# A filter and two mixture-of-experts layers: the second layer's routing is replaced by running ranks, the units are widened and the layers are joined

## The chip, the cores and the metric

The kernel runs on one core of one Trainium2 chip. The metric is the device time of one execution in microseconds (us). The kernel before takes 2363.86 us (median of three runs, 2362.45 to 2364.35).

## The reference

Everything is f32. A long convolution (by FFT) of x times v with a filter made by a small network gives the 22912 tokens of 128 features; two top-1 mixture-of-experts layers follow. Each has 8 experts with 1024 hidden features.

```python
def moe(x, w_gate, w1, w2):                 # layer a
    logits = x @ w_gate                     # (22912, 8)
    expert_idx = argmax(logits, axis=1)
    gate_w = softmax(logits)[expert_idx]
    for e in range(8):
        mask = expert_idx == e
        out[mask] = gate_w[mask] * (maximum(x[mask] @ w1[e], 0) @ w2[e])

def moe2(x, w_gate, w_output_gate, w1, w2): # layer b, on the output of layer a
    ...                                     # the same, and each row of out
    out[mask] *= sigmoid(x[mask] @ w_output_gate[:, e])
```

## The kernel before, in words

The kernel is a row of blocks; between two blocks all engines meet at a barrier. The filter, the convolution and the gating of layer a (which writes the gated rows to `token_rows` in HBM) are not touched by the change. Behind them stand four blocks: route a, mixture a, route b, mixture b.

**Routing (`route`).** The tokens of an expert get consecutive slots; each expert's stretch is rounded up to 256 slots. There are 97 pairs of 128-slot tiles. TensorE counts (L833, L834), VectorE scans the counts (L890), derives 8-element columns (L891 to L897), adds and picks each token's slot (L898 to L906), and then 45 steps (49 in route b) build one-hot rows on ScalarE and VectorE (L864, L868, L921, L924), with which TensorE inverts the map (L842): `pick` says for each slot which row to gather. Beside it SP loads all of w1 and w2 (16 DMAs of 512 KB, L815 and L817). ScalarE copies w1 into fp32r "high" parts (L857) and GpSimd subtracts them for the "low" parts (L826).

**Mixture (`mixture`).** A step handles one pair, 256 slots, one expert. GpSimd gathers the rows (L1034), TensorE transposes them (`turn`, L1072), ScalarE and VectorE split x into high and low (L1141, L1191). ScalarE copies the expert's two w1 parts (L1136); VectorE copies w2 high (L1186) and GpSimd (layer a) or VectorE (layer b) makes w2 low (L1010). A product is three matmuls, high by high, high by low and low by high (L1077 to L1079):

```python
pe.matmul(o, w[0], x[0], start=start, stop=False)
pe.matmul(o, w[0], x[1], start=False, stop=False)
return pe.matmul(o, w[1], x[0], start=False, stop=stop)
```

TensorE's order in step i is the first product of pair i into banks 0 to 3 (24 matmuls of 256 columns), `turn` of pair i+1, `turn_rows` of pair i-2, and the second product of pair i-1 (24 matmuls into bank 5). ScalarE takes relu of each bank (L1162), VectorE the rest (L1201); the hidden tile `ht` has two buffers. `turn_rows` turns the output back to rows; in layer a by a matmul with the identity and layer b's gate columns beside it (L1109). For every two pairs of layer a VectorE and ScalarE choose layer b's expert (`choose`, `top1`), and SP stores the rows in slot order (L1023). In layer b GpSimd scatters the rows to the output (L1044). All engines but GpSimd run these steps in a loop; each engine works strictly in its own order and waits on semaphores.

Of the kernel before, what the change touches and what calls it, by code (L numbers as in the profile page):

```python
# [13 lines left out]

# [4 lines left out]
P = 128  # L19
# [19 lines left out]
Q = 2 * T2  # L39
FC = FF // P  # L40
# [3 lines left out]
W = D + 1  # L44
# [4 lines left out]
def dft_tables():  # L49
# [72 lines left out]
def build(nc, xc, vc, post, hw1, hw2, gates, w1a, w2a, w1b, w2b, ctab, btab, out, places, bplaces):  # L122
    ctx = ExitStack()
    with ctx:
# [7 lines left out]
        slot_rows = nc.dram_tensor("slot_rows", (1 + Q * P, W), F32, kind="Internal").ap()  # L132
# [21 lines left out]

        last = Space(nc, nc.sbuf_usable_end - (Q * (2 * E + 4 + 4) + 4 * T2 + 4 * 32))
        member = sb("member", [P, Q, E], BF16, stack=last)
        pick = sb("pick", [P, Q], I32, stack=last)
        dest = sb("dest", [P, Q], stack=last)
        expert_at = sb("expert_at", [P, T2], I32, stack=last)

        w_space = Space(nc, low)
        weights = (w_space.take("w1_parts", [P, 2, E * FF], F32R), w_space.take("w2_whole", [P, E * FF]))

# [387 lines left out]
        for tag, nq, source, target, w1, w2 in (("a", QA, token_rows, slot_rows, w1a, w2a),  # L551
                                                ("b", Q, slot_rows, out, w1b, w2b)):
            route(nc, sem, sb, Space(nc, behind_weights), tag, nq, bank, const, sconst, member, pick, dest,
                  expert_at, weights, w1, w2)
            mixture(nc, sem, sb, Space(nc, behind_weights), tag, bank, weights, const, gate_s, member, pick,
                    dest, expert_at, source, target)
# [75 lines left out]
def gating(nc, sem, sb, stack, bank, big, consts_in, const_dmas, const, gate_s, member, token_rows):  # L632
# [142 lines left out]
def route(nc, sem, sb, stack, tag, nq, bank, const, sconst, member, pick, dest, expert_at, weights, w1, w2):  # L775
# [3 lines left out]

    NE, part = nq * E, nq // 4  # L780
# [16 lines left out]
    slots, mine = (w[:, 0:NE].rearrange("p (q e) -> p q e", e=E) for w in whole[0:2])  # L797
# [12 lines left out]
    with nc.Block() as block:  # L810
# [64 lines left out]
        def _(dve):  # L875
# [37 lines left out]
            if tag == "b":  # L913
                V.scalar_tensor_tensor(cols["value"][:, :], dest[:, :], NOWHERE, const("slot"), ALU.is_lt, ALU.mult)
# [365 lines left out]
```

## Time and profile before

| what | value |
|---|---|
| profiled execution | 2363.83 us |
| its span, first to last instruction | 2361.7 us |
| TensorE busy | 2230.4 us, 94% |
| VectorE busy | 1851.1 us, 78% |
| GpSimd busy | 1638.6 us, 69% |
| ScalarE busy | 1233.8 us, 52% |
| mean granted TensorE clock | 0.95 |
| DMA | 119.44 MB, 51 GB/s |

PE is TensorE's matmuls, PEld its weight loads, DVE VectorE, ACT ScalarE, POOL GpSimd, SP the engine that issues plain DMAs; SPq is SP's queue. A matmul's start is exact, its duration is modelled, so TensorE's pace is read from the distance of starts. An f32 matmul is recorded twice (two records to one instruction), an fp32r matmul once. Busy shares are means over stages.

### The profile page before, as it was taken

To read this page: it belongs to the slowest core of one execution; us is meant where nothing else is said; L and a number is where in the kernel's file an instruction comes from. 1 tells how busy PE (TensorE), PEld (TensorE's weight loads), DVE (VectorE), ACT (ScalarE), POOL (GpSimd) and SP (SyncE) were. 2 spreads that over 40 slices of the span, in tenths; PEclk is the share of its full clock that TensorE was granted. 3 is DMA by queue.
4 is the path that set the end of the run, shared out by engine and by line. 5 is a ranking of instruction groups with operands and counts; after the bars stand their busy time and mean duration, and the time that the engine had idled before them with its cause. 6 is when DMAs were issued, how large, how long until landed. Compare 5 with 4: busy or idle time off the path is not lost. (4 is left out here: it accounts for less than half of the span.)

```text
span 2361.7 us, 55985 instructions
## 1 busy us (share of the span) xinstructions
PE 2230.4 (94%) x15678; PEld 2075.8 (88%) x15678; DVE 1851.1 (78%) x4187; ACT 1233.8 (52%) x2380; POOL 1638.6 (69%) x1677
## 2 busy tenths in 40 slices
PE   7999999999998984899999999995789999999998
PEld 5888888888886984799999999995789999999997
DVE  3888888888887669777777777777977777777775
ACT  2111111111110226877777777774777787878775
POOL 1999999999997123267666676764127777777775
PEclk8999999999999556999999999998899999999999
DMA  3111111111110224011111111114101111111111
GB/s 105 45 53 50 47 53 50 48 52 50 53 50 25 89 111 142 11 38 38 43 40 43 41 40 43 38 43 139 26 15 42 41 42 43 40 42 43 41 42 27
DMA packets 95450, 119.44 MB, mean 51 GB/s; under 512 B 14640, under 2 KB 81203, under 8 KB 95284
## 3 DMA queue, kind: packets, MB, share of 16 engines
q1 hardware_dynamic: 76788, 81.72, 11.5%
q0 software_dynamic: 18624, 37.30, 6.3%
q8 instruction: 13, 0.21, 0.0%
q14 instruction: 25, 0.20, 0.0%
HBM read 82.41 MB, written 37.46 MB: 51 GB/s over the span
## 5 line engine op out<-in xcount | busy, mean ns | idle before, releaser
L322 ACT ACTIVATE uparts<-us 128x540 fp32r<-128x540 f32 x64 | 41.9, 654 | 589.2 <-PE bank L351 463.8
L1044 POOL DMA_INDIRECT out<-orow,idx x194 | 257.2, 1326 | 101.0 <-issue 56.9
L1034 POOL DMA_INDIRECT xg_a<-token_rows,pick x194 | 200.1, 1031 | 161.9 <-issue 109.5
L1010 POOL TENSOR_TENSOR w2s_a<-w_whole,w2s_a 128x1024 fp32r<-128x1024 f32 x97 | 233.6, 2409 | 110.0 <-DVE w2s_a L1186 108.8
L1034 POOL DMA_INDIRECT xg_b<-slot_rows,pick x194 | 190.4, 981 | 147.2 <-SPq L1013 80.9
L1201 DVE SCALAR_TENSOR_TENSOR ht_a<-bank,ht_a 128x512 fp32r<-128x512 f32 x388 | 249.1, 683 | 52.6 <-ACT ht_a L1162 52.6
L1201 DVE SCALAR_TENSOR_TENSOR ht_b<-bank,ht_b 128x512 fp32r<-128x512 f32 x388 | 248.7, 683 | 0.7 <-ACT ht_b L1162 0.6
L414 DVE TENSOR_TENSOR tmp<-bank,consts 90x512 f32<-90x512 f32 (+1 forms) x320 | 197.0, 616 | 51.2 <-POOL yb L498 38.2
L1077 PE MATMUL bank<-ht_a,w2s_a 128*128 128x256 f32 x776 | 228.1, 294 | 0.0
L1077 PE MATMUL bank<-ht_b,w2s_b 128*128 128x256 f32 x776 | 227.2, 293 | 0.0
L497 POOL TENSOR_TENSOR side<-tmp 90x256 f32<-90x256 f32 (+1 forms) x320 | 212.3, 664 | 18.0 <-DVE tmp L416 13.5
L1077 PE MATMUL bank<-xt_a,w1s_a 128*128 128x256 f32 x776 | 220.9, 285 | 2.7 <-DVE xt_a L1191 2.7
L1077 PE MATMUL bank<-xt_b,w1s_b 128*128 128x256 f32 x776 | 220.9, 285 | 2.5 <-DVE dest L1194 2.5
L1079 PE MATMUL bank<-xt_b,w1s_b 128*128 128x256 f32 x776 | 220.8, 284 | 0.0
L1078 PE MATMUL bank<-xt_b,w1s_b 128*128 128x256 f32 x776 | 220.7, 284 | 0.0
L1079 PE MATMUL bank<-xt_a,w1s_a 128*128 128x256 f32 x776 | 220.7, 284 | 0.0
L1078 PE MATMUL bank<-xt_a,w1s_a 128*128 128x256 f32 x776 | 220.5, 284 | 0.0
L1079 PE MATMUL bank<-ht_a,w2s_a 128*128 128x256 f32 x776 | 219.3, 283 | 0.0
L1078 PE MATMUL bank<-ht_a,w2s_a 128*128 128x256 f32 x776 | 219.3, 283 | 0.0
L1079 PE MATMUL bank<-ht_b,w2s_b 128*128 128x256 f32 x776 | 219.2, 282 | 0.0
L1078 PE MATMUL bank<-ht_b,w2s_b 128*128 128x256 f32 x776 | 218.8, 282 | 0.0
L1162 ACT ACTIVATE ht_b<-bank 128x512 fp32r<-128x512 f32 x388 | 210.5, 599 | 8.4 <-PE bank L1079 3.4
(193 smaller groups left out, 7396.6 us busy)
## 6 DMA issues: line engine op xcount, KB each, us to landing
slot_rows<-srow SPq DMA_DIRECT2D x49, 258.0 KB, 3.1
us<-xc SPq DMA_DIRECT2D x64, 180.0 KB, 2.4
vs<-vc SPq DMA_DIRECT2D x64, 180.0 KB, 2.3
xe<-xc SPq DMA_DIRECT2D x64, 180.0 KB, 2.3
token_rows<-arow SPq DMA_DIRECT2D x18, 640.0 KB, 2.9
raw_a<-w1a SPq DMA_DIRECT2D x8, 512.0 KB, 7.4
w_whole<-w2a SPq DMA_DIRECT2D x8, 512.0 KB, 7.5
raw_b<-w1b SPq DMA_DIRECT2D x8, 512.0 KB, 7.5
```

Source lines behind the costliest of these rows:

```text
L322: nc.scalar.activation(uparts[:, r, 0].rearrange("p s n -> p (s n)"), us[:, r].rearrange("p s n -> p (s n)"), ACT.Copy).then_inc(u_hi, 1)
L414: nc.vector.tensor_tensor(a.rearrange("p (a n) -> p a n", n=n), v, cos.unsqueeze(1).broadcast_to(shape), ALU.mult)
L497: nc.gpsimd.tensor_tensor(dst[0], a[:, 0:h], b[:, h:2 * h], re_op)
L1010: ops.tensor_tensor(w2s[:, r, 1, :], w2_whole[:, bass.ds(at, FF)], w2s[:, r, 0, :].bitcast(F32), ALU.subtract).then_inc(w2_staged, 1)
L1034: nc.gpsimd.indirect_dma_start(xg[:, 2 * r + c, :], None, source, bass.IndirectOffsetOnAxis(ap=pick[:, 2 * g + c:2 * g + c + 1].bitcast(U3 ...
L1044: nc.gpsimd.indirect_dma_start(target, bass.IndirectOffsetOnAxis(ap=idx2[:, 2 * r + c:2 * r + c + 1].bitcast(U32), axis=0), orow[:, 2 * r ...
L1077: pe.matmul(o, w[0], x[0], start=start, stop=False)
L1078: pe.matmul(o, w[0], x[1], start=False, stop=False)
L1079: return pe.matmul(o, w[1], x[0], start=False, stop=stop)
L1162: nc.scalar.activation(ht[:, r, 0, 512 * b:512 * b + 512], bank[:, b, :], ACT.Relu).then_inc(hid_hi, 1)
L1201: nc.vector.scalar_tensor_tensor(ht[:, r, 1, cols], bank[:, b, :], 0.0, ht[:, r, 0, cols].bitcast(F32), ALU.max, ALU.subtract).then_inc(hi ...
```

## The change

Layer b is not routed by a second `route`. While layer a runs, `choose` gives each finished set of 512 slots a place: two small matmuls (`rank`) count how many tokens of each expert stand above a slot, a running count per expert (`run`) adds those of earlier sets, and GpSimd scatters the rows (gate, final destination and 128 features) into `regions`, one stretch of HBM per expert. Layer b then reads plain runs of rows by SP, six units deep. 41 units of each layer have 512 slots (`QUADS`), 15 have 256 (`SINGLES`); `route` numbers slots accordingly. The two layers share one block: each engine's program of layer b follows its program of layer a without a barrier. SP loads layer b's weights into the place of layer a's once the last unit's slices of these are split. Second products run one chunk behind the first, in slots of one chunk each, and `ht` has one buffer. The layers' programs are written out in full.

```diff
+QUADS = (-(-NTOK // 256) - E) // 2
+SINGLES = PAIRS_FILLED - 2 * QUADS
+UNITS = QUADS + SINGLES
+SETS = QUADS + (SINGLES + 1) // 2
+CAP = -(-NTOK // 512) * 512 + 512
+NULL = E * CAP
...
-        for tag, nq, source, target, w1, w2 in (("a", QA, token_rows, slot_rows, w1a, w2a),
-                                                ("b", Q, slot_rows, out, w1b, w2b)):
...
+        route(nc, sem, sb, Space(nc, behind_weights), bank, const, sconst, member, pick, dest, skip, run, expert_at_a,
+              weights, w1a, w2a)
...
+            @block.tensor
+            def _(pe):
+                a.tensor(pe)
+                b.tensor(pe)
...
@@ route @@
-            link(V.tensor_scalar(e8i["cnt_i"][:, :].unsqueeze(2), run[:, :, nq:nq + 1], 255.0, None, ALU.add))
...
+            count_units(V, link, e8, e8i, run[:, :, nq:nq + 1])
+            link(V.tensor_scalar(e8["less_lim"][:, :], e8["taken"][:, :], -512.0, None, ALU.mult))
+            V.tensor_tensor(based, run[:, :, 0:nq], e8["less_lim"][:, :].unsqueeze(2).broadcast_to([P, E, nq]),
+                            ALU.add)
...
+            link(V.scalar_tensor_tensor(mine, slots, 0.0, per_expert["more"], ALU.is_ge, ALU.mult))
+            link(V.tensor_tensor(shift, mine, per_expert["offset"], ALU.add))
+            link(V.tensor_tensor(slots, slots, shift, ALU.add))
...
+def count_units(V, link, e8, e8i, total):
+
+    link(V.tensor_scalar(e8i["cnt_i"][:, :].unsqueeze(2), total, 255.0, None, ALU.add))
+    link(V.tensor_scalar(e8i["pairs_i"][:, :], e8i["cnt_i"][:, :], 8, None, ALU.logical_shift_right))
...
+    link(V.tensor_tensor(e8["single_starts"][:, :], e8["single_ends"][:, :], e8["singles"][:, :], ALU.subtract))
...
@@ first_layer: sync, gpsimd, tensor, scalar, vector @@
+    def sync(sp):
...
+        sp.wait_ge(w1_staged, 2 * UNITS)
+        sp.wait_ge(w2_staged, UNITS)
+        w1_next, w2_next = next_weights
+        for k in range(E):
+            sp.dma_start(w1_next[:, k * FF:(k + 1) * FF], w1b[k]).then_inc(next_in, 16)
+            sp.dma_start(w2_next[:, k * FF:(k + 1) * FF].rearrange("p (c d) -> p c d", d=D),
+                         w2b[k].rearrange("(c p) d -> p c d", p=P)).then_inc(next_in, 16)
...
+        for s, (i, g) in enumerate(SLOTS):
+            if g == 0 and i + 3 < UNITS:
+                gather(i + 3)
+            for m in sets_at(s, 14):
+                scatter(m)
...
+        def layer1(u, g):
...
+            wait(pe, hid_lo, groups_before(u) + g - 3)
+            per = 8 // groups_of(u)
+            n = 512 // per
+            for h in range(per):
+                f = g * per + h
+                mm = product(bank[:, g % 4, h * n:(h + 1) * n], [w1s[:, r, a, f * P:(f + 1) * P] for a in range(2)],
+                             [xt[:, r, a, 0:n] for a in range(2)], True, True)
+            mm.then_inc(hid_done, 1)
...
+        def rank(m, kept):
+
+            pe.wait_ge(scanned, m + 1)
+            pe.wait_ge(x_kept, kept)
+            wait(pe, rank_read, m)
+            all4 = upto[:, m % 2, :, 3]
+            pe.matmul(bank[:, 4, 0:E], sconst("below"), all4, start=True, stop=True)
+            pe.matmul(bank[:, 4, E:2 * E], sconst("ones"), all4, start=True, stop=True).then_inc(ranked, 1)
...
+        for s, (i, g) in enumerate(SLOTS):
+            if i < UNITS:
+                layer1(i, g)
+            if 1 <= i <= UNITS and g:
+                per = groups_of(i - 1) // groups_of(i)
+                for k in range(g * per if g > 1 else 0, (g + 1) * per):
+                    layer2(i - 1, k)
+            if g == 0 and i + 1 < UNITS:
+                turn(i + 1)
+            if g == 1 and 0 <= i - 2 < UNITS:
+                turn_rows(i - 2)
+            for m in sets_at(s, 9):
+                rank(m, min(i + 2, UNITS))
...
+        def keep_hidden(u, g):
+            act.wait_ge(hid_done, groups_before(u) + g + 1)
+            if u:
+                act.wait_ge(hid_read, groups_before(u - 1) + (g + 1) * (groups_of(u - 1) // groups_of(u)))
+            nc.scalar.activation(ht[:, 0, 512 * g:512 * g + 512], bank[:, g % 4, :],
+                                 ACT.Relu).then_inc(hid_hi, 1)
...
+        for s, (i, g) in enumerate(SLOTS):
+            quad = i < QUADS
+            if g == 0 and 0 <= i - 2 < UNITS:
+                keep_y(i - 2)
+            if i < UNITS:
+                keep_hidden(i, g)
+            if g == 0 and i + 1 < UNITS:
+                keep_x(i + 1)
+            if g == (1 if quad else 0) and i < UNITS:
+                stage_w2(i)
+            if g == 2 and 0 <= i - 2 < UNITS:
+                keep_rows(i - 2)
+            if g == (2 if quad else 1) and i + 1 < UNITS:
+                stage_w1(i + 1, 0)
+            if g == (3 if quad else 2) and i + 1 < UNITS:
+                stage_w1(i + 1, 1)
+            for m in sets_at(s, 3):
+                exps(m)
+            for m in sets_at(s, 8):
+                gate_exp(m)
...
+        for s, (i, g) in enumerate(SLOTS):
+            if i < UNITS:
+                keep_hidden(i, g)
+            if g == 1 and i + 1 < UNITS:
+                keep_x(i + 1)
+            if g == 2 and i < UNITS:
+                split_w2(i)
+            for after in range(14, 0, -1):
+                for m in sets_at(s, after):
+                    choose(m, after)
...
@@ second_layer: sync, scalar, vector @@
+    def sync(sp):
+        for k in range(4):
+            sp.wait_ge(over.rows_out[k], 16 * sum(tiles_in_set(m) for m in range(k, SETS, 4)))
+        sp.wait_ge(over.null_out, 16)
+        sp.wait_ge(tails_out, 16 * E)
+        sp.wait_ge(listed, 2)
+        for u in range(UNITS):
+            k, n = u % DEEP, tiles_of(u)
+            if u >= DEEP:
+                sp.wait_ge(rows_out[k], done_in(k, u - DEEP))
+            at = sp.value_load(row_at[0:1, u:u + 1], min_val=0, max_val=NULL if n == 2 else NULL - 512)
+            sp.dma_start(xg[:, 4 * k:4 * k + n, :],
+                         regions[bass.ds(at, n * P), :].rearrange("(c p) d -> p c d", p=P)).then_inc(rows_in[k], 16)
...
+        act.wait_ge(listed, 2)
+        act.wait_ge(over.next_in, 32 * E)
+        act.wait_ge(over.hid_read, groups_before(UNITS))
+        stage_w1(0)
+        keep_x(0)
...
+        V.tensor_scalar(tail_at[:, :], run[:, :], 1.0, None, ALU.add).then_inc(listed, 1)
+        link(V.tensor_tensor(e8["count"][:, :], run[:, :], const("region"), ALU.subtract))
+        count_units(V, link, e8, e8i, e8["count"][:, :].unsqueeze(2))
```

`choose` in the new kernel is cut into 14 stages, one a slot, from slot 1 of two units behind on (`sets_at`); each stage holds one to three operations of 4 to 32 elements. In layer b ScalarE copies w1 and w2 high and VectorE subtracts both (`split_w1`, `split_w2`), and VectorE multiplies the turned rows by the gate (`keep_rows`).

## Rows read from the trace of the kernel before

**Rows 1.** Busy time of each engine by stretch (us, times), granted clock, DMA share, GB/s.
```profile
990.00:1624.00 634.00, 629.59 (x5235) 628.61 (x5236) 485.54 (x1446) 459.51 (x822) 430.94 (x289) 0.99 0.15 40
1745.00:2352.00 607.00, 603.37 (x5042) 602.36 (x5042) 471.67 (x873) 473.63 (x870) 441.86 (x382) 0.99 0.16 40
```

**Rows 2.** Timeline of TensorE in layer a: start us, duration us, line, operation.
```profile
1305.47 0.38 PE L1072 MATMUL bank<-consts,xg_a 128*128 128x128 f32 x2
1305.69 0.65 PE L1109 MATMUL bank<-ident_gates,yt_a 128*128 128x144 f32 x4
1306.09 0.37 PE L1077 MATMUL bank<-ht_a,w2s_a 128*128 128x256 f32 x1
1306.30 0.28 PE L1078 MATMUL bank<-ht_a,w2s_a 128*128 128x256 f32 x1
...
1311.93 0.38 PE L1072 MATMUL bank<-consts,xg_a 128*128 128x128 f32 x2
```

**Rows 3.** Timeline of TensorE in layer b, one pair.
```profile
2009.29 0.38 PE L1072 MATMUL bank<-consts,xg_b 128*128 128x128 f32 x2
...
2015.48 0.38 PE L1072 MATMUL bank<-consts,xg_b 128*128 128x128 f32 x2
```

**Rows 4.** Timeline of TensorE at the seam between the layers.
```profile
1622.90 0.28 PE L1079 MATMUL bank<-ht_a,w2s_a 128*128 128x256 f32 x1
...
1745.47 0.58 PE L1077 MATMUL bank<-xt_b,w1s_b 128*128 128x256 f32 x1 [1.01 <-DVE dest L1194]
```

**Rows 5.** SP's queue in route b; then issues with KB and us to landing.
```profile
1631.90 3.92 SPq L815 DMA_DIRECT2D raw_b<-w1b  x8
1635.87 18.53 SPq L817 DMA_DIRECT2D w_whole<-w2b  x8
...
w_whole<-w2b SPq DMA_DIRECT2D x8, 512.0 KB, 7.3
```

**Rows 6.** Groups by line, 960 to 1630: busy us, mean ns | idle before.
```profile
L1201 DVE SCALAR_TENSOR_TENSOR ht_a<-bank,ht_a 128x512 fp32r<-128x512 f32 x388 | 249.1, 683 | 52.6 <-ACT ht_a L1162 52.6
...
L1162 ACT ACTIVATE ht_a<-bank 128x512 fp32r<-128x512 f32 x388 | 210.5, 601 | 8.2 <-PE bank L1079 3.1
L1136 ACT ACTIVATE w1s_a<-w_parts 128x1024 fp32r x194 | 204.7, 1056 | 4.8 <-PEq L810 4.6 <-issue 0.3
L1034 POOL DMA_INDIRECT xg_a<-token_rows,pick x194 | 200.1, 1031 | 161.9 <-issue 109.5 <-DVE xt_a L1191 48.7
...
L1141 ACT ACTIVATE xt_a<-bank 128x256 fp32r<-128x256 f32 x97 | 36.7, 378 | 2.6 <-PE bank L1072 2.6
```

**Rows 7.** Timeline of VectorE: first and last of the last choice's 18 operations.
```profile
1624.64 0.19 DVE L596 TENSOR_SCALAR sh_a<-bank 128x32 f32<-128x32 f32 x1 [0.91 <-PE bank L1109]
...
1627.87 0.16 DVE L1220 COPY srow<-dest 128x4 f32<-128x4 f32 x1
```

**Rows 8.** Groups by line, 1700 to 2362.
```profile
L1044 POOL DMA_INDIRECT out<-orow,idx x194 | 257.2, 1326 | 101.0 <-issue 56.9 <-DVE idx L1238 42.5 <-ACT orow L1173 1.5
...
L1010 DVE TENSOR_TENSOR w2s_b<-w_whole,w2s_b 128x1024 fp32r<-128x1024 f32 x97 | 118.9, 1226 | 16.3 <-DVE w2s_b L1186 9.5
```

**Rows 9.** Timeline of TensorE in the convolution: f32 matmuls of 256 columns.
```profile
404.60 0.59 PE L362 MATMUL bank<-side,consts 90*90 90x256 f32 x2
405.03 0.59 PE L363 MATMUL bank<-side,consts 90*90 90x256 f32 x2
```

**Rows 10.** Timeline of route a: VectorE, GpSimd, ScalarE.
```profile
892.45 2.14 DVE L891 TENSOR_SCALAR cnt_i_a<-scratch_a 128x8 int32<-128x8 f32 x1
...
901.55 2.25 DVE L897 TENSOR_TENSOR base_a<-ends_a,padded_a 128x8 f32<-128x8 f32 x1
...
913.66 1.65 DVE L906 TENSOR_REDUCE slot_f_a<-scratch_a 128x180 f32<-128x1440 f32 x1
...
890.25 21.86 POOL L826 TENSOR_TENSOR w_parts<-raw_a,w_parts 128x1024 fp32r<-128x1024 f32 x8 [8.31 <-ACT w_parts L857]
...
916.38 0.99 ACT L864 ACTIVATE apart_a<-consts,less_row_a 128x128 f32<-128x128 f32 x3 [16.39 <-DVE less_row_a L910]
```

More of the change, by code:

```diff
@@ L13 @@
 from contextlib import ExitStack
+from dataclasses import dataclass
 import numpy as np
@@ L772, in _, with route @@
                 body(2 * m + 3, 1, m + 1)
-def route(nc, sem, sb, stack, tag, nq, bank, const, sconst, member, pick, dest, expert_at, weights, w1, w2):
+def route(nc, sem, sb, stack, bank, const, sconst, member, pick, dest, skip, first_run, expert_at, weights, w1, w2):
+    nq, tag = QA, "a"
     NE, part = nq * E, nq // 4
@@ L954, in mixture, with first_layer @@
+@dataclass
+class Programs:
+    sync: object
+    gpsimd: object
+    tensor: object
+    scalar: object
+    vector: object
+@dataclass
+class Finished:
+    rows_out: list
+    null_out: object
+    next_in: object
+    rank_read: object
+    rows_kept: object
+    hid_read: object
+    w2_staged: object
+def first_layer(nc, sem, shared, sb, stack, bank, weights, next_weights, w1b, w2b, const, sconst, gate_s, pick, dest, skip,
+              expert_at, run, source, regions):
     w1_parts, w2_whole = weights
@@ new lines, in first_layer @@
+    gates_in, null_out, next_in = sem("gates_in"), sem("null_out"), sem("next_in")
+    xt, w1s, w2s, ht, yt = shared
+    xg = sb("xg_a", [P, 16, D], stack=stack)
+    TURNED = D + 2 * E
+    srow = sb("srow", [P, 4, 4, 2 + TURNED], stack=stack)
+    ident_gates = sb("ident_gates", [P, TURNED], stack=stack)
+    t8 = {k: sb(f"{k}_a", [P, 2, 4, E], stack=stack) for k in ("sh", "ex", "eq2", "one", "z1", "slots", "mine")}
+    t4 = {k: sb(f"{k}_a", [P, 2, 4], stack=stack) for k in ("mx", "mx2", "sum", "sum2", "zsel", "exz", "den", "rank")}
@@ new lines, in first_layer, with sets_at, expert @@
+    member = sb("member_a", [P, 2, E, 4], BF16, stack=stack)
+    upto = sb("upto_a", [P, 2, E, 4], BF16, stack=stack)
+    before = sb("before_a", [P, 2, E], stack=stack)
+    place = sb("place_a", [P, 4, 4], I32, stack=stack)
+    STEPS = UNITS + 5
+    SLOTS = slots_of(STEPS)
+    CLOSED = [SLOTS.index((closer_of(m) + 2, 1)) for m in range(SETS)]
+    def sets_at(s, after):
+        return [m for m in range(SETS) if CLOSED[m] + after == s]
+    def expert(eng, u):
+        return eng.value_load(expert_at[0:1, u:u + 1], min_val=0, max_val=(E - 1) * FF)
```

810 lines of the change are left out of this document (519 added, 291 removed).

## The prediction

> **What bounds the kernel now.** I read the busy times of the page first, where TensorE leads. That is an average, so the second view is the table by stage [rows 1]: in the two expert layers (990 to 1624 and 1745 to 2352 us) TensorE is busy 99% at a granted clock of 0.99, and VectorE, ScalarE and GpSimd 68 to 78%. Between the layers lies the second routing. So three things can be won or lost: the time of one unit of the layers, the seam, and the routing ahead of the first layer.
>
> Third, TensorE's own timeline. In layer a one pair of slot tiles takes 1311.93 - 1305.47 = 6.46 us [rows 2]. The matmuls of the two products follow each other at (1311.93 - 1306.30) / 47 = 0.120 us; the 48 of them make 5.75 us. What is left, 0.71, is two transposes (0.22), two turnings back (0.40) and 0.09 more on the first matmul after them. In layer b the pair takes 2015.48 - 2009.29 = 6.19 us [rows 3]. No row of these stretches shows TensorE waiting.
>
> Fourth, the seam: the last matmul of layer a ends at 1622.90 + 0.28 = 1623.2, the first of layer b starts at 1745.47 [rows 4]: 122.3 us.
>
> **The seam: -97 us (-82 to -104).** Routing b, both barriers and the 49 one-hot steps behind them go. What is late next, counted from T0, the end of layer a's last matmul: (1) The weights of layer b. SP issues them in 16 DMAs once the last unit's slices are split, by the order of the slots some 3.5 us ahead of T0. In the old kernel 16 such issues run from 1631.90 to 1654.40, 22.5 us, and one lands 7.3 us after its issue [rows 5], the last ones with the queue draining; I take arrival at T0 + 21.5. (2) The last set's choice: two copies of a 256-column tile (0.38 each [rows 6]) and a turning, then the chain, which today takes 1624.64 to 1628.03 = 3.4 us for 18 small operations [rows 7], now some 22 and three crossings to other engines: T0 + 7; two scatters at 1.3 us [rows 8] and their landing: T0 + 12. (3) The lists of layer b, some 27 small VectorE operations at 0.2 us: T0 + 13. ScalarE writes the eight tails beside it. (4) SP is in order: the row loads stand behind the 16 weight loads on its queue and behind (2) and (3); the first lands at about T0 + 22.5. Then transposes 0.7, copy 0.6, subtraction 0.7: first product at T0 + 25. So the weights, not the routing, end last here. Bounds: 18 us if the last loads drain at once, 40 us if lists, tails and loads go one after the other.
>
> **The unit.** 41 units per layer get 512 slots, 15 keep 256 (the 97 pairs are 2 x 41 + 15). A unit of 512 has 48 matmuls of 512 columns in place of 96 of 256. The trace has no such matmul. Upper bound: twice the row, 0.240. Lower: an f32 product of 256 columns takes 0.43 us in two records [rows 9], four times 0.107; read as four streams, each record streams 512 columns in 0.215 and keeps almost nothing over them. I set 0.216. Of the 0.120, 256 columns at 2.4 GHz are 0.107 and 0.013 is left; I take it as paid once a matmul: 0.213 + 0.013 = 0.227, which is nearest to the row of the same operand kind. 48 x 0.227 = 10.9 us.
>
> The Trainium skill (TensorE: Matmul & The Clock Gate, section Back-to-back issue gap) gives the isolated gap as columns over 2.4 GHz plus 2.5 ns; [rows 2] differ, with 13 ns over the columns. By that rule the sum would go with the lower bound (the second rival).
>
> Layer a, 512 slots: 10.9 + four transposes 0.44 + four turnings 0.80 + three changes of operand kind 0.27 + two rank matmuls (no row; 0.05 to 0.2 by the transposes' 0.11; 0.12) = 12.5. Then a new wait: before the rank matmuls TensorE waits for the second half of the next unit's x, because both use bank 4. In that slot VectorE's order is hidden subtraction, ranking, hidden subtraction, x subtraction, and the first of these waits for ScalarE, which waits for the second product of the same slot. Counted from slot 1 with 0.55 to 0.68 us a step [rows 6], x is ready at 4.65 to 4.8, TensorE is there at 4.4. Behind the wait stand all the products of the unit. I take 0.4 (0 to 1.0): 12.9 us against 2 x 6.46 = 12.9. So the wider matmul gains nothing in layer a.
>
> The other engines per 512 slots there: ScalarE 8 x 0.60 + 3 x 1.06 (both halves of w1 and now w2) + 3 x 0.6 + 0.5 = 10.3 us; VectorE 8 x 0.62 + 0.62 + 1.2 + some 21 x 0.2 = 11.0; GpSimd 4 x 1.03 + 4 x 1.33 [rows 6, 8] = 9.4 and the gaps between issues, without the subtraction of w2, which VectorE takes over. All under 12.9, so hidden, but VectorE by little: its cover ends if the choice costs 0.1 us more an operation.
>
> Layer a, 256 slots: ScalarE has 4 x 0.60 + 3 x 1.06 + 3 x 0.38 + 0.25 = 7.0 us against TensorE's 6.5, so ScalarE paces them; with strict order I take 7.4 (6.6 to 8.5). Layer a: 41 x 12.9 + 15 x 7.4 - 97 x 6.46 = +13 us (-10 to +50).
>
> Layer b, 512 slots: 10.9 + 0.44 + 0.44 + 0.18 = 11.96; VectorE 8 x 0.62 + 0.62 + 2 x 1.23 [rows 8] + 0.69 = 8.7, ScalarE 8.1: hidden. No rank, no choice. Units of 256: 6.4 of TensorE's, VectorE 6.0; 6.6. Layer b: 41 x 11.96 + 15 x 6.6 - 97 x 6.19 = -11 us (-35 to +20). Row loads by SP, six units ahead, replace the gathers; each unit's 266 KB has six units' time to land.
>
> **Routing a: +10 us (+5 to +14).** On its chain five operations of 8 elements take 2.25 us each, from 892.5 to 903.8, because GpSimd's subtractions run beside them (890.25 to 912.11); the same kind takes 0.2 elsewhere [rows 7, 10]. Now it is 13 and four small ones around the big addition. At 2.3 us some eight are done at 912; the other ones, at 0.2, end at 913.5; then six wide operations of 1440 elements at 1.65 and 2 us for four of 360 columns, casts 1.0: the one-hot loop starts at about 927 in place of 916.4. **First unit: +3 us:** four gathers of 1.03 us [rows 6], not two, ahead of the first transposes, and a wider x. **End: 0** (-3 to +3): the last unit has 256 slots as before.
>
> **Sum.** -97 + 13 - 11 + 10 + 3 = -82. The profiled execution took 2363.83 us, 2.1 over its span of 2361.7, and lies 0.03 from the median 2363.86. Forecast: 2363.8 - 82 = 2282 us; its own range by the bounds above, not all at one end at once, is 2258 to 2308.
>
> **Rivals.**
> 1. The forecast, 2282: chance 0.55.
> 2. A 512-column matmul loses no fixed time: 0.216. For it speak [rows 9], against it the 13 ns of [rows 2]. 48 x 0.011 = 0.53 us a unit; all 41 of layer b, half of those in layer a, where the x wait grows: -33, 2249 us. 0.14.
> 3. Time goes with columns: 0.240. 48 x 0.013 = 0.62 a unit, both layers, +51, less 16 as the rank's wait is then covered: 2317 us. For it speaks that 0.120 is all that fp32r rows of this shape show. 0.12.
> 4. The hand-over through the one hidden buffer sets the pace, and the kernel is slower. Place: ScalarE's relu of a chunk now waits until the second product has read the same chunk of the unit before, so ScalarE and VectorE can't run ahead, and TensorE needs a bank back three slots later. Three slots are 4.4 us; relu 0.6, subtraction 0.68 and what is queued between them in slots 1 to 3 (copies of w1, rows and x; VectorE's x and w2) make 3 to 4. Each 0.1 us a slot beyond that costs 8 x 82 x 0.1 = 66 us. It decides from 0.125 us a slot (82 us); at 0.15 the time is 2282 + 98 = 2380 us. Against it: only slots 1 to 3 are full, 4 to 7 give time back. 0.09.
> 5. The change does not close the seam: loads, lists, tails and rows go in a row, with GpSimd's last scatters behind, and the gap is 60 us: 2317 us. For it speaks SP's strict order. 0.06.
> 6. The layers are now written out in full, no longer in loops; if each fetch of code stalls TensorE, it costs. The old trace can't price it; GpSimd's part was written out already and its issues are 1.0 to 1.3 us each [rows 6, 8]. Bounds: 0 to 40 us; 2300 to 2322. 0.03.
> 7. Spacing of matmuls that does not grow with columns: then VectorE would pace layer a at 11.0 and layer b at about 9: 41 x (1.9 + 3) = -200, 2082 us. The rows speak against it: 0.43 for f32 at 256 columns, 0.22 for two of 128. 0.01. [...]
>
> About 0.2% (4.7 us) is what a measurement of this kernel can tell from no change. Range for 8 in 10: 2240 to 2330; it holds cases 1, 2, 3, 5 and 6 but for their edges and leaves out 4 and 7. Faster 0.90, within 0.2% 0.01, slower 0.09 (case 4).
>
> **What would show it.** Per step: 512-column matmuls 0.227 apart in mid-unit; units of 12.9 us in layer a and 12.0 in layer b; a TensorE wait on x ahead of the rank matmuls of some 0.4 us; units of 256 slots in layer a at 7.4 with ScalarE never idle; 25 us without matmuls between the layers, ended by the weights; the first one-hot matmul 10 us later. The prediction is wrong if the seam exceeds 40 us, if the units of layer b exceed 12.4, or if TensorE waits in every slot of layer a.

## The result and the profile after

The changed kernel takes 2308.16 us, the median of four runs (2306.57 to 2310.68), beside 2363.93 for the kernel before: a ratio of 0.977 (0.975 to 0.978). The forecast was 2282, its range 2240 to 2330. So the sign and the range held, and 26 of the 82 us forecast did not come.

The profiled execution has a span of 2304.8 us, 56.9 less than before. TensorE's timeline splits this into five stretches:

| stretch | before, us | after, us | difference | forecast |
|---|---|---|---|---|
| start to the first product of layer a | 992.2 | 1005.9 | +13.7 | +13 |
| layer a, first to last product | 631.0 | 650.9 | +19.9 | +13 |
| seam, last product of a to first of b | 122.3 | 33.1 | -89.2 | -97 |
| layer b, first to last product | 604.9 | 599.3 | -5.6 | -11 |
| last product to the end of the span | 11.3 | 15.6 | +4.3 | 0 |

The table by stage shows where to look. Its columns: stretch and its length, then busy us (and instructions) of TensorE, its weight loads, VectorE, ScalarE and GpSimd, granted clock, DMA share, GB/s. The row of the large units of layer b (1700 to 2200) is as full of TensorE as [rows 1]. The row of its small units is not: 78.1 of 90 us.

```profile
1015.00:1650.00 635.00, 612.59 (x3291) 512.98 (x3290) 441.42 (x1412) 452.29 (x800) 377.85 (x360) 1.00 0.15 38
1650.00:1700.00 50.00, 17.14 (x85) 13.45 (x83) 24.29 (x106) 12.65 (x26) 13.75 (x14) 0.66 0.81 227
1700.00:2200.00 500.00, 497.56 (x2420) 415.17 (x2421) 363.87 (x507) 309.12 (x506) 162.81 (x164) 1.00 0.15 42
2200.00:2290.00 90.00, 78.08 (x626) 75.34 (x624) 65.30 (x95) 54.36 (x95) 25.55 (x26) 1.00 0.11 30
```

**Large units.** TensorE's timeline in layer a, the rows that answer to [rows 2]. From the first line to the last one ahead of the transposes (L1185) it is 26 matmuls of 512 columns: 5.90 / 26 = 0.227 us. The transposes of two units lie 12.71 us apart, where [rows 2] gave 2 x 6.46. No line here has a wait in brackets.

```profile
1226.18 0.39 PE L1190 MATMUL bank<-xt,w1s 128*128 128x512 f32 x1
...
1232.08 0.39 PE L1192 MATMUL bank<-xt,w1s 128*128 128x512 f32 x1
1232.31 0.60 PE L1185 MATMUL bank<-consts,xg_a 128*128 128x128 f32 x4
...
1237.38 0.17 PE L1238 MATMUL bank<-upto_a,small 128*128 128x8 bf16 x1
...
1245.02 0.60 PE L1185 MATMUL bank<-consts,xg_a 128*128 128x128 f32 x4
```

**Small units.** In layer b two of them lie 7.35 us apart, with 0.89 us in which TensorE stands before the first product. TensorE first, then ScalarE in the same stretch: its relu of a unit's first chunk (L1597) waits 2.69 us for a second product (L1522), and the copy of x and the copy of the next unit's w1 are queued behind it.

```profile
2218.87 0.35 PE L1520 MATMUL bank<-xt,w1s 128*128 128x256 f32 x1 [0.89 <-issue]
...
2226.22 0.36 PE L1520 MATMUL bank<-xt,w1s 128*128 128x256 f32 x1 [0.89 <-issue]
```

```profile
2221.63 0.60 ACT L1597 ACTIVATE ht<-bank 128x512 fp32r<-128x512 f32 x1 [2.69 <-PE bank L1522]
2222.13 0.38 ACT L1591 ACTIVATE xt<-bank 128x256 fp32r<-128x256 f32 x1
2222.39 1.06 ACT L1581 ACTIVATE w1s<-w_next 128x1024 fp32r x1
```

In layer a the small units lie 7.92 and 9.06 us apart in turn. TensorE's waits in layer a (1015 to 1650; line, what it waited for, us in total, times, longest) all lie behind 1535, in its small units: before the transposes, which wait until VectorE has read the rank (L1416), before the first product (L1190) and before the rank (L1238):

```profile
PE bank L1185 <- DVE run L1416: 7.2, 7, 1.1
PE bank L1190 <- issue: 7.1, 6, 1.2
PE bank L1238 <- issue: 6.5, 7, 1.0
```

**The seam.** SP's queue, then ScalarE, then TensorE. The last product of layer a starts at 1656.51. SP issues the first weights at 1653.07 and the last at 1676.71. ScalarE's copy of the first w1 slice starts at 1686.86 and names the weights as what it waited for, 9.3 us after the last issue ended. The rows are as late: loads issued at 1681.28, first transposes at 1687.19.

```profile
1653.07 0.35 SPq L1142 DMA_DIRECT2D w_next<-w1b  x1
...
1676.71 0.88 SPq L1143 DMA_DIRECT2D w_next<-w2b  x1
1681.28 6.47 SPq L1495 DMA_DIRECT2D xg_b<-regions  x6
```

```profile
1686.86 1.06 ACT L1581 ACTIVATE w1s<-w_next 128x1024 fp32r x1 [25.58 <-DMA w_next<-w2b]
```

```profile
1656.51 0.28 PE L1192 MATMUL bank<-ht,w2s 128*128 128x256 f32 x1
...
1687.19 1.09 PE L1515 MATMUL bank<-consts,xg_b 128*128 128x128 f32 x4 [25.75 <-DMA xg_b<-regions]
1689.93 0.80 PE L1520 MATMUL bank<-xt,w1s 128*128 128x512 f32 x1 [1.65 <-DVE xt L1639]
```

**Routing a.** VectorE, then GpSimd. As in [rows 10], operations of 8 elements take 2.3 us while GpSimd subtracts, and 0.17 right after. The loop begins at 926.39; 927 was forecast.

```profile
907.95 2.38 DVE L1047 TENSOR_TENSOR quad_starts_a<-quad_ends_a,quads_a 128x8 f32<-128x8 f32 x1
910.37 0.17 DVE L1048 TENSOR_SCALAR since_a<-quad_starts_a 128x8 f32<-128x8 f32 x1
...
926.39 0.29 DVE L967 TENSOR_SCALAR row_one_a<-consts,row_f_a 128x128 f32<-128x128 f32 x1
```

```profile
889.71 20.59 POOL L872 TENSOR_TENSOR w_parts<-raw_a,w_parts 128x1024 fp32r<-128x1024 f32 x8 [8.14 <-ACT w_parts L903]
```

### The profile page after: what moved, and what is told of

It reads as the page before. It is cut to its first block, busy times and chain, and to the rows that moved or that the text cites. A ratio compares the mean times of both kernels' runs of the same rounds, so it can differ in the third digit from the quotient of the medians.

```text
span 2304.8 us, 39955 instructions
## 1 busy us (share of the span) xinstructions
PE 2135.5 (93%) x11440; PEld 1802.0 (78%) x11440; DVE 1697.3 (74%) x3720; ACT 1050.5 (46%) x1907; POOL 1331.4 (58%) x1572
## 3 DMA queue, kind: packets, MB, share of 16 engines
q10 hardware_dynamic: 2176, 1.07, 0.2%
## 4 chain that ended last, share of the span: by engine, by line
PE 50%; issue 2%; DVE 1%; SPq 1%; ACT 1%; DMA 1%; POOL 0%; ACTq 0%; DVEq 0%; POOLq 0%
PE bank L1520 8%; PE bank L1522 8%; PE bank L1521 8%; PE bank L1190 8%; PE bank L1192 7%; PE bank L1191 7%; PE bank L1228 2%; PE bank L1185 1%; PE bank L1515 1%; PE bank L1557 1%; SPq L1142 1%; DVE w2s L1356 0%; DMA w_next<-w2b 0%; ACT ht L1280 0%; DVE ht L1350 0%
## 5 line engine op out<-in xcount | busy, mean ns | idle before, releaser
L1503 POOL DMA_INDIRECT out<-orow,xg_b x194 | 192.3, 991 | 430.2 <-DVE orow L1666 378.6
L1350 DVE SCALAR_TENSOR_TENSOR ht<-bank,ht 128x512 fp32r<-128x512 f32 x388 | 267.6, 691 | 193.8 <-ACT ht L1280 188.1
L1645 DVE SCALAR_TENSOR_TENSOR ht<-bank,ht 128x512 fp32r<-128x512 f32 x388 | 259.5, 687 | 160.0 <-ACT ht L1597 154.0
L1597 ACT ACTIVATE ht<-bank 128x512 fp32r<-128x512 f32 x388 | 229.3, 600 | 226.1 <-PE bank L1522 224.9
L1280 ACT ACTIVATE ht<-bank 128x512 fp32r<-128x512 f32 x388 | 232.8, 601 | 181.9 <-PE bank L1192 178.1
L1163 POOL DMA_INDIRECT regions<-srow,place_a x194 | 193.0, 995 | 211.4 <-DVE place_a L1431 157.2
L430 DVE TENSOR_TENSOR tmp<-bank,consts 90x512 f32<-90x512 f32 (+1 forms) x320 | 197.0, 616 | 51.8 <-POOL yb L514 38.5
L513 POOL TENSOR_TENSOR side<-tmp 90x256 f32<-90x256 f32 (+1 forms) x320 | 213.0, 666 | 17.2 <-DVE tmp L432 12.8
L514 POOL TENSOR_TENSOR side<-tmp 90x256 f32<-90x256 f32 (+1 forms) x320 | 213.1, 666 | 0.0
L432 DVE TENSOR_TENSOR tmp<-bank,consts 90x512 f32<-90x512 f32 (+1 forms) x320 | 195.9, 612 | 0.0
L1520 PE MATMUL bank<-xt,w1s 128*128 128x512 f32 (+1 forms) x448 | 173.4, 387 | 14.9 <-issue 12.0
L1190 PE MATMUL bank<-xt,w1s 128*128 128x512 f32 (+1 forms) x448 | 178.0, 397 | 9.0 <-issue 8.5
L389 PE MATMUL bank<-consts,yb 90*128 90x180 f32 x1024 | 167.3, 315 | 1.7 <-DVE tmp L432 1.7
L389 PEld LDWEIGHTS bank<-consts,yb 90*128 90x128 f32 x1024 | 161.6, 190 | 7.6 <-issue 2.3
L1520 PE MATMUL bank<-ht,w2s 128*128 128x512 f32 (+1 forms) x448 | 163.1, 364 | 1.3 <-DVE w2s L1657 1.3
L1190 PE MATMUL bank<-ht,w2s 128*128 128x512 f32 (+1 forms) x448 | 163.0, 364 | 1.3 <-DVE w2s L1356 1.3
L1192 PE MATMUL bank<-xt,w1s 128*128 128x512 f32 (+1 forms) x448 | 163.2, 364 | 0.0
L1522 PE MATMUL bank<-xt,w1s 128*128 128x512 f32 (+1 forms) x448 | 163.0, 364 | 0.0
L1191 PE MATMUL bank<-xt,w1s 128*128 128x512 f32 (+1 forms) x448 | 162.9, 364 | 0.0
L1521 PE MATMUL bank<-xt,w1s 128*128 128x512 f32 (+1 forms) x448 | 162.6, 363 | 0.0
```

The costliest lines, as they stand in the source:

```text
L389: mm = pe.matmul(o, yb[:, r, j, (2 * a + b) * N1:(2 * a + b + 1) * N1], const(g).rearrange("p (a n) -> p a n", a=2), start=(a == 0), stop= ...
L514: return nc.gpsimd.tensor_tensor(dst[1], a[:, h:2 * h], b[:, 0:h], im_op)
L1280: nc.scalar.activation(ht[:, 0, 512 * g:512 * g + 512], bank[:, g % 4, :], ACT.Relu).then_inc(hid_hi, 1)
L1350: V.scalar_tensor_tensor(ht[:, 1, cols], bank[:, g % 4, :], 0.0, ht[:, 0, cols].bitcast(F32), ALU.max, ALU.subtract).then_inc(hid_lo, 1)
L1597: nc.scalar.activation(ht[:, 0, 512 * g:512 * g + 512], bank[:, g % 4, :], ACT.Relu).then_inc(hid_hi, 1)
L1645: V.scalar_tensor_tensor(ht[:, 1, cols], bank[:, g % 4, :], 0.0, ht[:, 0, cols].bitcast(F32), ALU.max, ALU.subtract).then_inc(hid_lo, 1)
```

## The experiments

Each kernel is timed beside the kernel before on the same chip; ratios are to that one, as is the 0.977 of the changed kernel. Unless said otherwise, an experiment edits the changed kernel.

### The two halves of the hidden buffer

```diff
+def half_of(u):
+    return 0 if u < QUADS else 2048 * ((u - QUADS) % 2)
+def freed_by(u, g):
+    if u < QUADS:
+        return groups_before(u - 1) + g + 1
+    if u < QUADS + 2:
+        return groups_before(QUADS - 1) + 4 * (u - QUADS) + g + 1
+    return groups_before(u - 2) + g + 1
...
-                act.wait_ge(hid_read, groups_before(u - 1) + (g + 1) * (groups_of(u - 1) // groups_of(u)))
-            nc.scalar.activation(ht[:, 0, 512 * g:512 * g + 512], bank[:, g % 4, :],
+                act.wait_ge(hid_read, freed_by(u, g))
+            at = 512 * g + half_of(u)
+            nc.scalar.activation(ht[:, 0, at:at + 512], bank[:, g % 4, :],
```

Expected:

> A unit of 256 slots uses only half of the hidden buffer's columns; here such units take the two halves in turn, so ScalarE's relu of a chunk waits for the second product two units back, not one. Changed kernel: 2308.2 us, units of 256 slots 7.36 us apart in layer b and 8.5 in layer a, with some 0.9 us of TensorE idle in each of b. Theory (the hand-over through the one buffer paces the 15 small units of each layer): the idle ends, layer b's small units come to 6.6 us, layer a's to 7.2, together 15 x (0.75 + 1.3) = 31 us less, 2277 us (2270 to 2290). Rival 1 (ScalarE's and VectorE's own work paces them, 7.0 us in layer a and 6.0 in b): a small gain in a alone, 2290 to 2300. Rival 2 (the way of the staged weights from ScalarE through VectorE to TensorE sets the pace whatever the buffer does): no change, 2304 to 2312.

Measured: 2273.97 us, ratio 0.962 (0.961 to 0.964), 34 us less. In the traces layer a takes 632.3 us (650.9) and layer b 583.2 (599.3). Small units of layer b lie 6.18 us apart without a wait, those of layer a 6.54 and 7.7 in turn. The relu's longest wait in a small unit is now 0.84 us, for its own chunk. TensorE, then ScalarE:

```profile
2190.71 0.38 PE L1530 MATMUL bank<-consts,xg_b 128*128 128x128 f32 x2
2196.89 0.38 PE L1530 MATMUL bank<-consts,xg_b 128*128 128x128 f32 x2
```

```profile
2190.91 0.60 ACT L1613 ACTIVATE ht<-bank 128x512 fp32r<-128x512 f32 x1 [0.33 <-PE bank L1537]
```

Both rivals fall: the engines' own work and the staging of the weights are unchanged, and the time went. The hand-over through one buffer cost the 15 small units of both layers 34 us.

### Weight loads sooner

```diff
         sp.wait_ge(w1_staged, 2 * UNITS)
-        sp.wait_ge(w2_staged, UNITS)
```

Expected:

> SP starts layer b's weight loads when the last w1 slice of layer a is split, and no longer waits for the last w2 slice (which lies elsewhere). Theory (the seam of 33 us is set by the weight loads: 24.5 us of issues and their landing, on one queue): the loads start 7 to 9 us sooner, the row loads behind them on the queue too, the seam falls to 25 us, kernel 2300 us (2298 to 2303). Rival (the last set's choice, its scatters and the row loads behind these are as late as the weights: the rows landed at the same time as the weights, at 1687): the seam falls by 0 to 3 us only, 2305 to 2309, and TensorE's first transpose then waits on rows issued behind the last scatter.

Measured: 2303.39 us, ratio 0.974 (0.972 to 0.976), 4.8 us less; seam 27.3 us. The interval touches that of the changed kernel (0.975 to 0.978), so the gain rests on the trace too, where the layers are as long as before and the seam is 5.9 us shorter. Neither theory alone: the loads start at 1648.45, 11.3 us ahead of layer a's last product (3.4 before), but only 6 us of the 8 come through. In the chain of waits at the seam (start, us, what) the rows now end last. They wait for the last of ScalarE's eight tails (two tiles of padding written behind each expert's rows), whose transfer takes 5.8 us:

```profile
1674.20 0.36 ACTq L1607
1674.94 5.77 DMA regions<-consts
1680.88 0.48 SPq L1493
1681.88 2.83 DMA xg_b<-regions
1684.84 1.10 PE bank L1514 x4
```

### Weight loads last

```diff
         sp.wait_ge(w2_staged, UNITS)
+        for k in range(4):
+            sp.wait_ge(rows_out[k], 16 * sum(tiles_in_set(m) for m in range(k, SETS, 4)))
         w1_next, w2_next = next_weights
```

Expected:

> SP waits, before it loads layer b's weights, until all scatters of layer a have landed, as behind a barrier; lists, tails and row loads stay as they are. Theory (of the 89 us that the seam lost, part is the second routing and part the overlap of the loads with the end of layer a): the loads start at about 1676 in place of 1653 and take 22 to 25 us of issues and 9 us to land, then the row loads: seam 33 + 22 = 55 us, kernel 2330 us (2325 to 2335); so about 22 of the 89 us come from the overlap and 67 from the routing that is gone. Rival (freed of the scatters and tails the loads run faster, at 16 issues without a full queue): +12 or less, under 2320. Second rival (the row loads behind add a further step): over 2338.

Measured: 2321.39 us, ratio 0.983 (0.981 to 0.984), 13 us more; seam 48.3 us. That lies in no range; the rival was nearer. Alone, the sixteen issues take 1673.42 to 1693.4, 20.0 us, and the last lands 8 us after its issue began; beside the scatters and tails they took 24.5. So of the 89 us that the seam lost, some 74 are the second routing and 15 the overlap. The stretch of the loads shows no other engine at work and the 16 DMA engines full (share 1.04, then GB/s): the 28 us from the first issue to the last landing are the time that the bytes take, not a cost of the issues.

```profile
1673.00:1701.00 28.00, 0.00 (x0) 0.00 (x0) 0.00 (x0) 0.00 (x0) 0.00 (x0) 0.50 1.04 315
```

### Second product back in the same slot

```diff
-            if 1 <= i <= UNITS and g:
+            if 1 <= i <= UNITS:
...
-                for k in range(g * per if g > 1 else 0, (g + 1) * per):
+                for k in range(g * per, (g + 1) * per):
```

Expected:

> The second product's first chunk goes back from slot 1 into slot 0 of the next unit; nothing else changes. This undoes 'one chunk behind'. If the hand-over of the hidden buffer paces the small units: ScalarE's first relu of a unit waits for the second product of the unit before in slot 1; in slot 0 that comes 0.7 to 1.4 us sooner, the small units lose most of their idle (6.8 us in b, 7.9 in a), 15 x (0.5 + 0.6) = 17 us less, 2291 us; units of 512 slots unchanged at 12.7 and 11.8. If the chunk behind is what keeps TensorE fed in the large units (its second product must wait for the copy of y before): 0.3 to 1 us of idle at the head of each, 82 x 0.3 to 1 = 25 to 80 us more, 2333 to 2390. If neither: 2308.

Measured: 2355.55 us, ratio 0.996 (0.995 to 0.997), 47 us more. Both effects are there, the first in layer a alone. Large units go from 11.8 to 12.6 us in layer b and from 12.7 to 13.35 in layer a: TensorE stands 0.60 us before the first second product of a unit, whose bank ScalarE is still copying to y (1905.86 + 0.59 in its row). Small units gain 1 us each in layer a, and nothing in b. 41 x (0.83 + 0.62) - 15 x 1 = +44. TensorE, then ScalarE:

```profile
1906.55 0.47 PE L1520 MATMUL bank<-ht,w2s 128*128 128x512 f32 x1 [0.60 <-issue]
...
1919.17 0.47 PE L1520 MATMUL bank<-ht,w2s 128*128 128x512 f32 x1 [0.60 <-issue]
```

```profile
1905.86 0.59 ACT L1604 ACTIVATE yt<-bank 128x512 f32<-128x512 f32 x1
```

### Two narrow matmuls for one wide

```diff
-            pe.matmul(o, w[0], x[0], start=start, stop=False)
-            pe.matmul(o, w[0], x[1], start=False, stop=False)
-            return pe.matmul(o, w[1], x[0], start=False, stop=stop)
+            for c in range(0, o.shape[-1], 256):
+                oc, hi, lo = (a[:, c:c + 256] for a in (o, *x))
+                pe.matmul(oc, w[0], hi, start=start and c == 0, stop=False)
+                pe.matmul(oc, w[0], lo, start=False, stop=False)
+                mm = pe.matmul(oc, w[1], hi, start=False, stop=stop and c + 256 == o.shape[-1])
+            return mm
```

Expected:

> The units of 512 slots stay, but each of their matmuls of 512 columns becomes two of 256 with the same operands: 96 in place of 48 a unit. Theory (each matmul pays some 13 ns beside its columns: 0.120 us for 256, 0.2275 for 512): 96 x 0.120 - 48 x 0.2275 = 0.60 us more a unit, 41 x 0.60 = 25 us in layer b; as much in layer a, less up to 0.2 us a unit where the wait for the rank is now covered, 17 to 25; together 2350 us (2345 to 2358). Rival (the wide matmul is worth nothing, and what the change gave lies in the seam alone): 2306 to 2312. Second rival (the layers have an engine beside TensorE that paces them): under 20 us, 2308 to 2328.

Measured: 2347.11 us, ratio 0.993 (0.992 to 0.995), 39 us more. Large units take 12.4 us in layer b (two of its transposes below) and 13.17 in layer a: 41 x (0.56 + 0.44) = 41. So the wide matmul is worth 40 us, and TensorE paces the large units of both layers.

```profile
1909.32 0.60 PE L1518 MATMUL bank<-consts,xg_b 128*128 128x128 f32 x4
...
1921.70 0.60 PE L1518 MATMUL bank<-consts,xg_b 128*128 128x128 f32 x4
```

### Four units in flight, and five

```diff
-    DEEP = 6
+    DEEP = 4
```

Expected:

> Layer b has four units of rows in flight, not six; nothing else changes. Theory (a unit takes 11.8 us and its 266 KB land in 3 to 8 us, so two or three units are enough): no change, 2304 to 2312 us. Rival (the scatter of a unit's rows and the load into the same place make a round of over 3 units): TensorE waits at its first transpose, 1 to 3 us a unit in layer b, 2340 to 2450.

Measured: 2896.58 us, ratio 1.225 (1.223 to 1.227), 588 us more: far from the theory, and beyond the rival. TensorE's waits of layer b from 1700 to 2880, then SP's from 1700 to 2290:

```profile
PE bank L1515 <- DMA xg_b<-regions: 479.4, 52, 11.8
```

```profile
SPq L1494 <- DMA out<-orow,xg_b: 554.6, 24, 45.2
```

The chain of waits through one unit says why. VectorE's product with the gate (L1666) stands in slot 4 two units after the products; then come four scatters, the landing of the last, SP, and the load of the rows that take the place:

```profile
2003.56 0.61 DVE orow L1666
...
2008.58 0.31 issue
2008.89 2.13 DMA out<-orow,xg_b
...
2011.75 2.68 DMA xg_b<-regions
2014.47 1.11 PE bank L1515 x4
2015.59 0.43 PE bank L1520
```

That is 10.9 us in which TensorE has only the rest of its unit to do: 2.3 us here, and it waits 8.6. The waits come to 479 us, and some 109 are lost besides: behind each wait a matmul takes 0.43 us for a while, 512 columns at 1.2 GHz, the lower of the clock's two levels (mean granted clock 0.80 over 1700 to 2600; the changed kernel has 1.00 over 1700 to 2200). The same chain gives a count for five places, tried on the kernel with the two halves and the sooner loads (2267.78 us, below):

Expected:

> The kernel with the two halves and the sooner weight loads (2267.8 us), with five units of rows in flight in layer b in place of six. A place is free once the scatter of the unit in it has landed, and that scatter stands behind VectorE's product with the gate in slot 4 (3 in small units) two units later. From there to the transposes that need the next rows there are four slots with four places, one unit more with five. The way back took 0.7 + 0.9 + 4 x 1.29 + 2.1 + 0.7 + 2.7 = 12 us for 512 slots with four places, and TensorE stood 8.6 us a unit. Theory: with five 4 slots and a unit are 5.9 + 11.8 = 17.7 us, so the large units don't wait; small ones have 1.25 x 6.2 = 7.7 us against some 8.7 (two issues, not four), and wait 0.5 to 1.5 us each: 2267.8 + 7 to 22, 2275 to 2290 us. Rival (the loads are late for another cause, such as the share of the DMA engines): the large units wait too, 41 x 2 us or more, over 2350. Third: no wait at all, 2265 to 2270.

Measured: 2287.31 us, ratio 0.968 (0.966 to 0.969), 19.5 us more than six. The large units don't wait at all; nine small ones wait 14.3 us together. As the theory had it, near the upper end.

```profile
PE bank L1529 <- DMA xg_b<-regions: 14.3, 9, 3.6
```

### The routing: GpSimd's subtraction later, and on VectorE

```diff
         def _(pool):
+            pool.wait_ge(rows_known, 1)
             for k in range(E):
```

Expected:

> In the routing ahead of layer a, GpSimd's eight subtractions (2.57 us each, 889.7 to 910.3) wait until VectorE has finished the lists, so that they run beside the one-hot loop and not beside eight operations of 8 elements that took 2.1 to 2.4 us each. First matmul of layer a now 1005.9. Theory (GpSimd's subtraction holds up any VectorE operation of this kind until it ends): the small operations take 0.17 us, the one-hot loop starts some 17 us sooner, at 909, but its operations are held up in turn, and the loop, which VectorE and TensorE pace together, ends about where it did: 2300 to 2312 us. Rival (only some kinds of operation are held up, and the loop's aren't): 15 to 17 us less, 2291 to 2294. Third (the weights become late: the first unit waits for the low half of w1): over 2312.

Measured: 2309.37 us, ratio 0.977 (0.975 to 0.978), no change. VectorE's small operations take 0.17 us, and the operations of the one-hot loop are held up in their place: four of 196 columns take 9.36 us where they take 1.25. From the first memset of the routing to layer a's first product it is 1009.61 - 888.77 = 120.8 us, and 1005.92 - 885.13 = 120.8 in the changed kernel.

```profile
895.73 0.17 DVE L1041 TENSOR_SCALAR cnt_i_a<-scratch_a 128x8 int32<-128x8 f32 x1
...
913.15 2.26 DVE L968 TENSOR_SCALAR row_one_a<-consts,row_f_a 128x128 f32<-128x128 f32 x1
915.33 9.36 DVE L971 TENSOR_SCALAR tile_one_a<-consts,tile_f_a 128x196 f32<-128x196 f32 x4
...
932.34 1.25 DVE L971 TENSOR_SCALAR tile_one_a<-consts,tile_f_a 128x196 f32<-128x196 f32 x4
```

```diff
-            for k in range(E):
-                hi, lo = (w1_parts[:, part, k * FF:(k + 1) * FF] for part in range(2))
-                pool.wait_ge(hi_kept, k + 1)
-                nc.gpsimd.tensor_tensor(lo, raw[:, k % RAW, :], hi.bitcast(F32), ALU.subtract).then_inc(lo_kept, 1)
...
             value = const("row")
+            for k in range(E):
+                hi, lo = (w1_parts[:, part, k * FF:(k + 1) * FF] for part in range(2))
+                dve.wait_ge(hi_kept, k + 1)
+                V.tensor_tensor(lo, raw[:, k % RAW, :], hi.bitcast(F32), ALU.subtract).then_inc(lo_kept, 1)
```

Expected:

> The eight subtractions of w1's low half in the routing ahead of layer a move from GpSimd to VectorE, ahead of the one-hot loop; GpSimd has nothing to do there. Theory (a GpSimd subtraction of this size takes 2.3 to 2.6 us and VectorE does one operation in that time, whichever it is, so the eight cost VectorE 8 x 2.1 = 17 us wherever they lie; done by VectorE itself they cost 8 x 1.15 to 1.23 = 9.5 us): 7.5 us less, 2300.7 us (2298.5 to 2303). Rival (what slows VectorE's small operations is the loading of weights at over 300 GB/s at that time, not GpSimd): they stay at 2.2 us and the eight subtractions come on top, 2317 us.

Measured: 2301.03 us, ratio 0.973 (0.972 to 0.975), 7.1 us less. The eight take VectorE 9.17 us:

```profile
893.30 0.17 DVE L1041 TENSOR_SCALAR cnt_i_a<-scratch_a 128x8 int32<-128x8 f32 x1
...
910.73 9.17 DVE L963 TENSOR_TENSOR w_parts<-raw_a,w_parts 128x1024 fp32r<-128x1024 f32 x8
919.82 0.28 DVE L968 TENSOR_SCALAR row_one_a<-consts,row_f_a 128x128 f32<-128x128 f32 x1
```

The rival falls: the small operations take 0.17 us while the weights still load (403 GB/s from 893 to 896). In both traces an operation held up by GpSimd waits until the subtraction beside it is through, one operation to one subtraction, whether it has 8 elements or 196 columns. The Trainium skill (SBUF — State Buffer, Who interferes with whom) puts such waits down to an exclusive lock on a pair of ports that VectorE and GpSimd share, held for a whole instruction; the two traces agree, with 2.26 us for an operation that takes 0.28 alone.

VectorE's rows of the kernel before show two limits of this. An operation of 1440 elements (L898) takes 3.75 us beside the subtractions and its like takes 1.66 alone, so its own time comes on top. And four that read a bank beside their tile (L902) are not held up: 3.05 us amid the subtractions (890.25 to 912.11 [rows 10]), and 3.05 in the trace of this run without any (L943). That the bank is the reason is not tested.

```profile
903.84 3.75 DVE L898 TENSOR_TENSOR scratch_a<-scratch_a,base_a 128x1440 f32<-128x1440 f32 x1
907.63 3.05 DVE L902 TENSOR_TENSOR scratch_a<-scratch_a,bank 128x360 f32<-128x360 f32 x4
```

### Together

The two halves and the sooner loads:

Expected:

> The two halves of the hidden buffer for the small units (2274.0 alone) and the sooner weight loads (4.8 us less alone) together. If they act in different places, as the theory has it: 2308.2 - 34.2 - 4.8 = 2269 us (2266 to 2272). With faster small units the last unit's w1 is split nearer to the end of layer a, so the loads' head start shrinks a little: up to 2272. If both act on the same wait: 2274.

Measured: 2267.78 us, ratio 0.960 (0.959 to 0.961). With VectorE's subtraction as well:

Expected:

> The two halves of the hidden buffer for the small units, the sooner weight loads (2267.8 us with these two) and w1's low half made by VectorE. If they add: 2267.8 - 7.5 = 2260 us (2258 to 2263). If VectorE is no longer on the path of the routing once it is faster: 2264 to 2268.

Measured: 2260.25 us, ratio 0.956 (0.955 to 0.957). The three add. This kernel is 4.4% faster than the one before and 48 us faster than the change. What is left in its seam, 27.4 us, still ends with the tails and the rows behind them.

## Why the prediction was right, and where it was off

**The seam (-97 forecast, -89 measured)** is the change's gain, as forecast, and the weights end last. The start of the loads was right: 3.5 us ahead of layer a's end forecast, 3.4 measured. Wrong was the time from there: the loads were priced by their issues, and what sets their pace is that the DMA engines are full (share 1.07 at 306 GB/s from 1653 to 1686). The weights were to have landed 21.5 us after that end; they landed after 29.4. Sixteen issues took 24.5 us, not 22.5, as scatters and tails ran beside them, and I let the last ones land some 2.5 us after the queue was through, where [rows 5] had 7.3 for one; the last took 9.5. The next in that list was also nearer than forecast: with the loads sooner the rows ended last, at 1684.84, 3.3 us behind the weights (ScalarE's copy at 1681.56), so that this gave 5 us, not 8. The forecast put ScalarE's eight tails beside the lists, at no time of their own, and both done by T0 + 13; the lists held (T0 + 13.2 in the changed kernel), but with the loads sooner the last tail landed at T0 + 20.6, and SP waits for it before it issues the rows. Beside the weight loads a tail takes 7.4 to 8.8 us from issue to landing in the changed kernel, and 2.1 to 2.6 with the loads last.

**The unit of 512 slots** held: 0.227 us a matmul, to the third digit, and the narrow matmuls show by 39 us that this difference is real. The value between the bounds, a fixed 13 ns paid once a matmul, was the right choice; rivals 2 and 3 (0.216, 0.240) and 7 are out. The Trainium skill's 131 ns for sustained 512-column matmuls (TensorE: Matmul & The Clock Gate, Back-to-back issue gap) is not what these fp32r streams show. Units came to 12.7 (12.9 forecast) and 11.8 (11.96). The forecast wait on x before the rank, 0.4 us, is about 0.2 (1236.96 for the last product ahead of it, 1237.38 for the rank). None of the three signs named for a wrong prediction appeared: the seam is under 40 us, the units of layer b are under 12.4, and but for those 0.2 us TensorE waits in no slot of the large unit of layer a shown above.

**The small units failed.** Forecast: 7.4 us in layer a, paced by ScalarE, and 6.6 in b. Measured 8.5 and 7.35: 15 x (1.1 + 0.75) = 28 us, more than the whole miss of 26; the large units gave back 13, and the seam and the end took 8 and 4. The failed step is the sentence "ScalarE paces them": I added up ScalarE's work and took an eighth more for strict order, but never followed a small unit through its slots. Rival 4 had the mechanism, the hand-over through the one hidden buffer, with its place and price, but was asked only of units of eight slots, where slots 4 to 7 give time back. A small unit has no such slots: ScalarE's first relu waits until slot 1, and w1 for the next unit is split behind it. The forecast's own sign, ScalarE never idle there, showed the opposite: its relu waits 2.0 to 3.0 us for a second product there. The two halves remove this, and with them the units take 6.2 and 7.1 us, at or under the forecast.

**Routing and first unit (+13, measured +13.7)** held. The mechanism, small operations stretched beside GpSimd's subtraction, is confirmed twice. That the loop begins so near to the forecast is in part luck: the four operations of 360 columns were put at 2 us, where the trace of the kernel before has 3.05 (L902), and the small ones were through some 1.5 us sooner than forecast.

**The end (0, measured +4.3)**: GpSimd issues its last six scatters in a row from 2287.63, 1.29 us apart, and is through with them 5.8 us after the last product, where the kernel before took 4.5. Its closing DRAIN instruction then takes 8.07 us in place of 5.28. So 1.3 us are the scatters and 2.8 the DRAIN. The pace of the small units does not matter for it (15.6 us with the two halves too); why the DRAIN is longer no run shows.

**Right for the wrong reason.** The row loads cost nothing, as forecast, but not because "each unit's 266 KB has six units' time to land". A place is read for the last time three and a half units after its rows are turned, by the product with the gate. With six places 2.5 units, 29 us, are then left by the order of the slots for the chain of 11 us from that product to the next rows; with four it is half a unit, 6 us (2.3 in the chain shown, as VectorE runs behind TensorE), and the kernel loses 588.

**Code written out (rival 6)**: nothing of it shows. Large units of layer b take 11.8 us where the sum without such a cost was 11.96, and with the two halves the written-out small units of layer b lie 6.18 us apart, as the looped pairs of the kernel before did (6.19 [rows 3]). The rival's 0 to 40 us had no row behind them, and by them its range was 2282 to 2322, not from 2300.

## What to carry to other kernels

A buffer shared by units of two sizes must be followed slot by slot for the smaller size: sums of busy time per engine don't show a hand-over that leaves no slack. Count the depth of a ring of buffers from the last reader's place in the order, not from the load's time. Price large loads by the bytes that the DMA engines move, not by the issues on the queue. And move work from GpSimd to VectorE when GpSimd holds VectorE up for longer than VectorE itself would need.

## What the runs showed of the hardware

- One GpSimd subtraction of 128 x 1024 (2.3 to 2.7 us) lets one VectorE operation on tiles through, of 8 elements or of 196 columns alike; four that read a bank were not held up. VectorE does the same subtraction in 1.15 us. GpSimd's indirect DMAs at the seam don't do this: VectorE's operations of 4 to 32 elements take 0.15 to 0.27 us beside them.
- fp32r matmuls follow each other at 0.120 us for 256 columns and 0.227 for 512.
- Sixteen loads of 512 KB on SP's queue are issued in 20.0 us alone and in 24.5 beside scatters and tails; the last lands 8 to 9.5 us after its issue began. Alone they fill the 16 DMA engines at 315 GB/s.
- With a wait of some 9 us in every unit TensorE runs at the lower clock for a while behind each: with 479 us of waits the kernel is 588 us longer.
